# Routing between an attention stage and an expert stage: 22 of 24 chunks chosen early, per-tile row marks, other order of the tables

## The edit

- VectorE sums the partial logits straight out of PSUM; ScalarE's copy of them is gone, and `turn_x` now waits for the sum of the chunk before.
- The choice of the first 22 chunks (`EARLY`) is made by VectorE inside the last attention chunk, their rank matmuls ahead of the last `turn_x`; the last two chunks are chosen and ranked after it, and added.
- The first expert is worked out by itself, and its weights are loaded on that (`expert_0_ready`). The tables of tiles are made after `order`. GpSimd clears `xg` earlier.
- `row_hot` is made by 24 `tensor_scalar` compares with a float per partition, in place of 4 `tensor_tensor` compares; `col_hot` and `id_hot` are made in two halves.
- TensorE does 6 and 9 matmuls of a constant into an unused bank (`keep_busy`), after the rank matmuls and after those of `order`.
- The split of a gathered tile is signalled in two parts, so that TensorE can begin with the first.

```diff
+IDS = 2
+EARLY = NT - 2
+KEEP_CHOICE = 6
+KEEP_GATHER = 9
@@ SyncE
+            sp.wait_ge(expert_0_ready, 1)
+            first = sp.value_load(expert_0[0:1, 0:1], min_val=0, max_val=E - 1)
+            for q in range(EQ):
+                sp.dma_start(w_raw[:, q], w1[bass.ds(first, 1), q].rearrange("e p n -> (e p) n")).then_inc(raw_ld[q], 16)
             sp.wait_ge(experts_ready, 1)
             n_tiles = sp.value_load(tile_expert[0:1, NTE + 1:NTE + 2], min_val=FULL, max_val=NTE)
-            load(w1, 0, 0)
@@ GpSimd
-            pool.wait_ge(experts_ready, 1)
+            pool.wait_ge(chosen_ready, 2)
             nc.gpsimd.memset(xg[:], 0.0).then_inc(xg_zero, 1)
             pool.wait_ge(xg_zero, 1)
+            for h in range(IDS):
+                t = slice(h * NT // IDS, (h + 1) * NT // IDS)
+                at = NO_TOKEN // P - t.start
+                pool.wait_ge(cols_ready, h + 1)
+                nc.gpsimd.tensor_tensor(id_hot[:, t, 0, :], col_hot[:, t, :],
+                                        iota_b[:, at:at - NT // IDS:-1].unsqueeze(2).to_broadcast([P, NT // IDS, NG]),
+                                        ALU.mult).then_inc(chunk_ids, 1)
             for p in range(2):
                 pool.wait_ge(x_st[p], 16 * NT // 2)
-            n_tiles = pool.value_load(tile_expert[0:1, NTE + 1:NTE + 2], min_val=FULL, max_val=NTE)
...
             pool.wait_ge(order_ready, 1)
             gather(0)
+            pool.wait_ge(experts_ready, 1)
+            n_tiles = pool.value_load(tile_expert[0:1, NTE + 1:NTE + 2], min_val=FULL, max_val=NTE)
             gather(1)
@@ ScalarE
-                wait(act, lg_ready, g - 1)
                 for i in range(2):
-                    nc.scalar.activation(x_sb[p][:, :, i, :], ps_x[:, :, i * HALF:i * HALF + D], ACT.Copy)
-                last = nc.scalar.activation(part_lg[p][:], ps_x[:, :, PR:XW], ACT.Copy)
+                    last = nc.scalar.activation(x_sb[p][:, :, i, :], ps_x[:, :, i * HALF:i * HALF + D], ACT.Copy)
                 last.then_inc(x_ready, 1)
...
-            act.wait_ge(cols_ready, 1)
-            nc.scalar.activation(id_hot[:, :, 1, :], col_hot[:], ACT.Copy, scale=row).then_inc(ids_ready, 1)
+            for h in range(IDS):
+                t = slice(h * NT // IDS, (h + 1) * NT // IDS)
+                act.wait_ge(cols_ready, h + 1)
+                nc.scalar.activation(id_hot[:, t, 1, :], col_hot[:, t, :], ACT.Copy, scale=row).then_inc(row_ids, 1)
@@ VectorE
+            def sum_logits(g):
+                v.tensor_reduce(lg[:, bass.ds(g, 1), :], ps_x[:, :, PR:XW].rearrange("p a e -> p e a").unsqueeze(1),
                                 AX_X, ALU.add).then_inc(lg_ready, 1)
+            def highest(t, n):
+                per_tile = lambda x: x.unsqueeze(2).to_broadcast([P, n, E])
+                per_expert = lambda x: x.unsqueeze(1).to_broadcast([P, n, E])
+                then(v.tensor_tensor(lg[:, t, :], lg[:, t, :], bias_t[:, t, :], ALU.add))
+                then(v.tensor_reduce(top[:, t], lg[:, t, :], AX_X, ALU.max))
+                then(v.tensor_tensor(is_top[:, t, :], lg[:, t, :], per_tile(top[:, t]), ALU.is_equal))
+                then(v.tensor_tensor(is_top[:, t, :], is_top[:, t, :], per_expert(below_e), ALU.mult))
+            def choose(t, n):
+                then(v.tensor_reduce(best[:, t], is_top[:, t, :], AX_X, ALU.min))
+                v.tensor_tensor(chosen[:, :, t].rearrange("p e t -> p t e"), per_expert(below_e), per_tile(best[:, t]),
+                                ALU.is_equal).then_inc(chosen_ready, 1)
...
+                    if last_batch and c == NC - 1:
+                        steps[0] = 0
+                        dve.wait_ge(lg_ready, EARLY)
+                        highest(early, EARLY)
                     wait(dve, diagonal_0, g + 1)
...
+                    if last_batch and c == NC - 1:
+                        choose(early, EARLY)
                     if c or not first:
-                        sum_logits(g - 1, 1 - p)
+                        wait(dve, x_ready, g)
+                        sum_logits(g - 1)
...
+            then(v.tensor_tensor_scan(upto[:, 1:], one, ps_total, 0.0, ALU.mult, ALU.add))
+            v.tensor_tensor(early_n[:], before_late, before[:, :, 0], ALU.subtract)
+            v.tensor_tensor(place_e[:, :, early], before, rank[:, :, early], ALU.add)
+            dve.wait_ge(x_ps, NT)
+            sum_logits(NT - 1)
+            dve.wait_ge(lg_ready, NT)
+            highest(late, NT - EARLY)
+            choose(late, NT - EARLY)
+            dve.wait_ge(ranks_ps, 2)
+            then(v.tensor_tensor(count[:], early_n[:], ps_late, ALU.add))
...
+            for h in range(IDS):
+                t = slice(h * NT // IDS, (h + 1) * NT // IDS)
+                v.tensor_tensor(col_hot[:, t, :], iota_b[:, 0:NG].unsqueeze(1).to_broadcast([P, NT // IDS, NG]),
+                                col_b[:, t].unsqueeze(2).to_broadcast([P, NT // IDS, NG]), ALU.is_equal).then_inc(cols_ready, 1)
+            for t in range(NT):
+                last = v.tensor_scalar(row_hot[:, t, :], iota_b[:], row_f[:, t:t + 1], None, ALU.is_equal)
+                if (t + 1) % (NT // HOTS) == 0:
+                    last.then_inc(hots_ready, 1)
-            for h in range(HOTS):
-                part = slice(h * NT // HOTS, (h + 1) * NT // HOTS)
-                v.tensor_tensor(row_hot[:, part, :], iota_b[:].unsqueeze(1).to_broadcast([P, NT // HOTS, P]),
-                                row_b[:, part].unsqueeze(2).to_broadcast([P, NT // HOTS, P]), ALU.is_equal).then_inc(hots_ready, 1)
+            dve.wait_ge(ids_ps, 1)
+            then(v.tensor_scalar(tile_n[:], ps_id[:, 0, :], -float(P), float(NO_TOKEN), ALU.mult, ALU.add))
+            v.tensor_tensor(order[:], tile_n[:], ps_id[:, 1, :], ALU.add).then_inc(order_ready, 1)
             then(v.tensor_tensor(done[:], ...))      # the tables of tiles, now here
...
+            def tile_low(j):
+                wait(dve, xg_high, 2 * j + 1)
+                v.tensor_tensor(xg_lo[:, 0:2, :], bank[0].rearrange("p (k t) -> p k t", k=2), xg_hi[:, 0:2, :].bitcast(F32),
+                                ALU.subtract).then_inc(xg_split, 1)
+                wait(dve, xg_high, 2 * j + 2)
                 v.tensor_tensor(xg_lo[:, 2, :], ps_xg[2], xg_hi[:, 2, :].bitcast(F32), ALU.subtract).then_inc(xg_split, 1)
@@ TensorE
                 wait(pe, x_ready, g)
+                wait(pe, lg_ready, g)
...
+            def keep_busy(n):
+                for _ in range(n):
+                    pe.matmul(bank[6][:, 0:3 * P], ident, const[:, 0:3 * P], start=True, stop=True)
+            pe.wait_ge(chosen_ready, 1)
+            pe.matmul(ranks[:, :, 0:EARLY], causal_b[:], chosen[:, :, 0:EARLY], start=True, stop=True)
+            pe.matmul(ps_total.rearrange("p (e t) -> p e t", e=E), ones_b[:], chosen[:, :, 0:EARLY], start=True, stop=True).then_inc(ranks_ps, 1)
             turn_x(NT - 1, (NT - 1) % 2)
+            pe.wait_ge(chosen_ready, 2)
+            pe.matmul(ranks[:, :, EARLY:NT], causal_b[:], chosen[:, :, EARLY:NT], start=True, stop=False, skip_group_check=True)
+            for t in range(EARLY, NT - 1):
+                pe.matmul(ranks[:, :, NT - 1:NT], ones_b[:], chosen[:, :, t:t + 1], start=False, stop=True, skip_group_check=True)
+            for t in range(EARLY, NT):
+                last = pe.matmul(ps_late, ones_b[:], chosen[:, :, t], start=(t == EARLY), stop=(t == NT - 1))
+            last.then_inc(ranks_ps, 1)
+            keep_busy(KEEP_CHOICE)
             for t in range(NT):
...
             pe.matmul(bank[7][:, 0:FS * NG], ones_b[:], ...).then_inc(first_ps, 1)
+            keep_busy(KEEP_GATHER)
...
+                            if q == 0 and f == 0 and k == 2:
+                                wait(pe, xg_split, 2 * j + 2)
```

More of the change, by code:

```diff
@@ L114, in build @@
         last_tile = sb("last_tile", [P, 1], I32)
+        expert_0 = sb("expert_0", [P, 1], I32)
         mean = sb("mean", [P, FS])
@@ L120, in build @@
         logits = ExitStack()
-        sb("before_logits", [P, 2 * FFC * FW - 2 * NT * E - P], F32, logits)
+        sb("before_logits", [P, FFC * FW + FFC * FW // 2], F32, logits)
+        top = sb("top", [P, NT], F32, logits)
+        is_top = sb("is_top", [P, NT, E], F32, logits)
+        best = sb("best", [P, NT], F32, logits)
+        chosen = sb("chosen", [P, E, NT], BF16, logits)
+        upto = sb("upto", [P, 1 + E * EARLY], F32, logits)
+        early_n = sb("early_n", [P, E], F32, logits)
+        count = sb("count", [P, E], F32, logits)
+        over = sb("over", [P, E, FULL], F32, logits)
+        tiles = sb("tiles", [P, E], F32, logits)
+        tiles_upto = sb("tiles_upto", [P, E], F32, logits)
+        none = sb("none", [P, E], F32, logits)
+        expert_f = sb("expert_f", [P, 1], F32, logits)
+        done = sb("done", [P, NTE + 1, E], F32, logits)
+        done_n = sb("done_n", [P, NTE + 1], F32, logits)
+        moved = sb("moved", [P, NTE + 1], F32, logits)
```

(132 more changed lines are left out.)

## What the kernel has to compute

```python
state = w[None, :, :, None] * state + np.einsum('bhd,bhe->bhde', kt, vt)   # attention, per step
...
x = np.ascontiguousarray(attn_out.transpose(0, 2, 1, 3)).reshape(B * S, H * D)
logits = x @ w_gate + modality_bias[modality_id]
e_idx = np.argmax(logits, axis=1)
...
for e in range(E):
    mask = e_idx == e
    h = np.maximum(x[mask] @ w1[e], 0.0)
    out[mask] = gate_w[mask, None] * (h @ w2[e])
...
return (silu * val @ w_out).astype(np.float32)                             # dense layer
```

## The kernel as it stood

| what | value |
|---|---|
| time, median of 3 | 861.05 us (860.03 to 861.21) |
| time of the profiled execution | 858.51 us |
| its span | 856.7 us |
| TensorE busy | 809.5 us (94%) |
| VectorE, ScalarE, GpSimd busy | 353.0 (41%), 285.6 (33%), 157.8 us (18%) |
| chain that ended last | PE 88%, DVE 6%, issue 2%, DMA 1%, ACT 1% |
| granted TensorE clock, mean | 0.98 |

### One profiled run, no edit

The page is one execution under the profiler, slowest core; times in us unless marked ns, Lnnn a source line. Parts: engine busy times, 40 slices in busy tenths (PEclk is TensorE's granted clock), DMA queues, the critical chain, the costliest instruction groups (busy, mean ns, idle before and its releaser), DMA issues.

```text
span 856.7 us, 14691 instructions
## 1 busy us (share of the span) xinstructions
PE 809.5 (94%) x5219; PEld 743.3 (87%) x5219; DVE 353.0 (41%) x662; ACT 285.6 (33%) x678; POOL 157.8 (18%) x138
## 2 busy tenths in 40 slices
PE   4999994499999999998999999999999999999998
PEld 4898883399999999997889888988988898898888
DVE  8999996643325332234252144024214402420330
ACT  3676672343335343333222123023212212221320
POOL 7787670312222122221000000000000000000000
PEclk9999998599999999999999999999999999999999
DMA  8688861421226222112000100110010001000001
GB/s 251 204 260 246 243 193 47 165 94 64 80 74 218 92 71 76 67 56 71 0 2 19 56 1 0 39 35 0 18 55 0 0 37 37 0 18 19 1 0 38
DMA packets 29034, 63.15 MB, mean 74 GB/s; under 512 B 4786, under 2 KB 17358, under 8 KB 28992
## 3 DMA queue, kind: packets, MB, share of 16 engines
q1 hardware_dynamic: 24224, 52.71, 19.4%
q0 software_dynamic: 3584, 9.46, 3.4%
q10 hardware_dynamic: 1184, 0.45, 0.2%
HBM read 49.62 MB, written 14.56 MB: 75 GB/s over the span
## 4 chain that ended last, share of the span: by engine, by line
PE 88%; DVE 6%; issue 2%; DMA 1%; ACT 1%; POOL 0%; DVEq 0%; ACTq 0%; POOLq 0%
PE bank L1156 78%; PE bank L1078 2%; PE bank L1116 2%; PE bank L1088 2%; PE bank L1103 1%; PE bank L1111 1%; PE bank L1149 1%; DVE am L808 1%; PE bank L1197 1%; DMA turn_gate<-w_gate 1%; DVE rkt L795 1%; DVE am L826 1%; DVE row_hot L915 1%; DVE bonus L802 1%; DVE state L839 1%
## 5 line engine op out<-in xcount | busy, mean ns | idle before, releaser
L1156 PE MATMUL bank<-xn_hi,ffn_hi 128*128 128x512 f32 x432 | 168.9, 391 | 2.9 <-DVE xn_lo L1022 2.9
L1156 PE MATMUL bank<-xn_lo,ffn_hi 128*128 128x512 f32 x432 | 168.7, 391 | 0.0
L1156 PE MATMUL bank<-xn_hi,ffn_lo 128*128 128x512 f32 x432 | 168.6, 390 | 0.0
L1041 DVE TENSOR_TENSOR prod<-silu,bank 128x512 f32<-128x512 f32 x72 | 49.5, 687 | 281.5 <-ACT silu L724 281.5
L724 ACT ACTIVATE silu<-bank 128x512 f32<-128x512 f32 x72 | 43.1, 598 | 221.2 <-PE bank L1156 221.2
L1156 PEld LDWEIGHTS bank<-xn_hi,ffn_hi 128*128 128x128 f32 x432 | 81.5, 189 | 19.9 <-issue 3.1
L1156 PE MATMUL bank<-ffn_hi,hh 128*128 128x384 f32 x288 | 97.1, 337 | 0.0
L1156 PE MATMUL bank<-ffn_hi,hl 128*128 128x384 f32 x288 | 96.3, 335 | 0.0
L1156 PE MATMUL bank<-ffn_lo,hh 128*128 128x384 f32 x288 | 96.3, 334 | 0.0
L1156 PEld LDWEIGHTS bank<-xn_hi,ffn_lo 128*128 128x128 f32 x432 | 81.5, 189 | 17.0
L1156 PEld LDWEIGHTS bank<-xn_lo,ffn_hi 128*128 128x128 f32 x432 | 81.5, 189 | 16.9
(11 more groups left out here) (146 smaller groups left out, 1247.7 us busy)
## 6 DMA issues: line engine op xcount, KB each, us to landing
rk_in<-rk_t SPq DMA_DIRECT2D x24, 448.0 KB, 4.3
rkn_in<-rk_n SPq DMA_DIRECT2D x24, 384.0 KB, 4.7
ffn_raw<-ffn_w SPq DMA_DIRECT2D x12, 576.0 KB, 3.7
w_raw<-w SPq DMA_DIRECT2D x16, 384.0 KB, 4.6
y_in<-y_tok SPq DMA_DIRECT2D x6, 770.0 KB, 4.5
v_in<-v_n SPq DMA_DIRECT2D x24, 192.0 KB, 4.2
x_tok<-x_sb SPq DMA_DIRECT2D x24, 192.0 KB, 2.3
out<-o_sb SPq DMA_DIRECT2D x24, 192.0 KB, 1.8
```

The source lines that it names most:

```text
L1041: v.tensor_tensor(prod[f % 2][:], silu[f % 2][:], ps_v[f % 2], ALU.mult).then_inc(prod_ready, 1)
L1156: last = pe.matmul(dst, left[a], right[b2], start=first and n == 0, stop=end and n == 2)
```

## On the chip

Faster: a run takes 0.77% less time than it did.

The kernel takes 853.38 us (median of 4 runs, 852.37 to 855.04) against 860.54 us (median of 4, 858.73 to 861.21): a ratio of 0.9923, 95% interval 0.9902 to 0.9944, so a gain of 7.2 us with 4.8 to 8.4 us inside the interval. The forecast was 851.8 us, a gain of 9.2.

What follows compares the result with a forecast made beforehand. TensorE was taken to bound nearly the whole span except the routing's dependent chain. Gains of 4.5 + 2.4 - 0.3 + 0.6 + 2.0 = 9.2 us gave 851.8 us, range 849.0 to 855.5.

Steps and rivals of the forecast that it cites:

- Routing is the one stretch where TensorE is not the limit: From the last turn_x to the first expert product, 27.7 us with TensorE hardly working; shortening it shortens the kernel one for one.
- Choosing 22 chunks early and moving the tables: Between the last turn_x's end and col_hot: 10.3 us falls to an estimated 5.8, a gain of 4.5 us.
- The 24 small compares: Row marks: 5.08 us in four compares becomes 2.6 at 0.11 each, gaining 2.4; 0.3 may go to id_hot on GpSimd.
- The gather and its issue stay: Fetching the first tile after order: the gather's 3.28 us and its issue were taken as unchanged.
- The constant matmuls return 2.0 us of clock: Around the first tile: a low clock costs 1.5 us there and 0.8 in the transposes; about 2 should return.
- the milder danger: Nine constant matmuls run at the low clock and still occupy TensorE when the gather lands, giving 2 to 4 us back.
- The split of the gathered tile, signalled in two parts: At the first gathered tile, splitting in two parts gains 0.6 us.
- The strongest way to the other side: In attention, turn_x waits 0.5 us per chunk for VectorE's sum: 12 us lost, about 864 us; slower overall given 0.03.

## Review

### Why the prediction was right, and two terms of it were not

The main cause of the gain is the shorter dependent chain between the last attention matmuls (`turn_x`) and the column marks `col_hot`: 11.47 us before, 6.95 after. That is 4.52 of the 6.23 us by which the routing stretch, from the last `turn_x` to the transposes for the second tile, shrank in the traces (39.10 to 32.87). The measured medians differ by 7.2 us (4.8 to 8.4 within the interval). The last microsecond stays open, because the attention stage ahead varies by about 3 us between runs of kernels that share its code.

The time came out inside the range of 849.0 to 855.5 us, but the forecast gain of 9.2 us is nearer to the medians than to the 6.2 us of the stretch it was a sum for. That part is luck.

Step by step:

- **Routing is the one stretch where TensorE is not the limit, so what leaves the chain leaves the time.** Right. Behind it both kernels take the same within 0.3 us, and all eight traces of this case 680.0 to 680.4 us.
- **Choosing 22 chunks early and moving the tables gives 4.5 us.** Right, 4.52. The 5.8 us forecast from the end of the last `turn_x` to `col_hot` was 5.78, but it was an estimate without a sum of steps, so a hit this close is partly luck. With all chunks chosen again after the last attention matmuls, the piece grew by 2.78 us to 9.73. The other 1.74 is what that kernel left in place. It was not undone by itself, and by the rows it is made up of the tables moved behind `order` (1.28 us before, 144.63 to 145.91) and the logits summed straight from PSUM with ScalarE's copies out of the way (0.7), less 0.3 us for working out the first expert by itself.
- **The 24 small compares save 2.4 us on the row marks, less 0.3 for GpSimd.** Wrong: this is the step that failed. From the start of the column marks to `order` the kernel lost 0.42 us. I took 0.11 us per compare of 128 columns from two neighbours of 24 columns that started 0.08 us apart; undisturbed it takes 0.163 us, 3.91 us for the 24. And the 5.08 us of before were not all compare: three of its four instructions took about 0.945 us and one 2.55, while GpSimd was making `id_hot` from the column marks. The hold stayed with the new form. Two marks took 0.99 and 1.03 us in place of 0.24, and with `id_hot` moved to VectorE no mark took over 0.25 us and the 24 together 3.91 in place of 5.43. With the old compares put back in the kernel after, the marks took 5.07 us. The forecast put 0.3 us down to GpSimd; the hold is 1.5. The Trainium skill (SBUF — State Buffer, Who interferes with whom) says that a VectorE instruction with two SBUF inputs contends with a GpSimd instruction that reads SBUF, that one in a two-port mode contends with GpSimd as well, and that in that mode one of the two blocks for the whole of the other. The traces agree that there is a hold, 2.55 against 0.945 us for the old form and 1.03 against 0.24 for the new; which ports the compares used, they do not show. The Trainium skill (VectorE: DVE Perf Modes, The perf-mode tier table) has bf16 `tensor_scalar` at four times the base rate and `tensor_tensor` at twice, for 2,048 elements. Here that brought nothing at 128 columns an instruction: 3.91 us undisturbed, where four old compares at their undisturbed 0.945 us make at most 3.78.
- **The gather and its issue stay.** Nearly right: with no constant matmuls in the way, `order` to the transposes took 6.38 us against 6.70 before. Why it fell by 0.3 us was not tested.
- **The constant matmuls return 2.0 us of clock.** The clock's part was 2.22 us, more than forecast (transposes 1.53 to 0.67, first tile 10.26 to 8.90), but the net was less. With no constant matmuls at all the stretch was 1.45 us longer. The nine outlast the gather, and with seven the stretch shrank by 0.96 us. I had named this as the milder danger, with 2 to 4 us given back; it was about 1. The reason shows in the kernel after (us from the start, length, busy time and count of PE, PEld, DVE, ACT and POOL, clock, DMA share, GB/s). TensorE had no matmul for 3.85 us, from 147.25 to the first of `order` at 151.10, and from there the clock was at 0.50, the 1.2 GHz level. The nine constant matmuls begin at 154.45, and for more than 3 us they run at that level.

```profile
150.00:151.00 1.00, 0.00 (x0) 0.00 (x0) 1.00 (x6) 0.34 (x2) 0.26 (x1) 1.00 0.85 267
151.00:152.00 1.00, 0.57 (x7) 0.41 (x7) 1.00 (x7) 0.61 (x1) 0.00 (x0) 0.54 0.85 341
...
154.40:157.70 3.30, 3.30 (x8) 1.82 (x7) 2.32 (x10) 0.00 (x0) 1.35 (x2) 0.50 0.00 0
157.70:162.00 4.30, 4.30 (x14) 2.52 (x13) 2.97 (x4) 0.00 (x0) 1.25 (x1) 0.97 0.31 91
```

- **The split of the gathered tile, signalled in two parts, gives 0.6 us.** Right: 0.60, from the end of the transposes to the first product (1.40 us after, 2.00 before, by the chain's rows).
- **The strongest way to the other side, VectorE's sum holding each attention chunk, 12 us.** It happened in three of the 24 chunks, 1.6 us of waiting in all, the longest 1.0, where the kernel before had no such wait. No loss shows: the ten chunks around these waits took 50.77 us, against 51.02 before. In the kernels that share this attention the last `turn_x` starts between 137.35 and 140.64 us, against 137.25 in the one trace before, so a loss of some tenths of a microsecond is not excluded.

So the sum of 9.2 us came out at 6.2 in the traces: right to 0.1 us for the chain and the split, 2.5 too high for the marks (+2.1 forecast, -0.42 measured), 0.5 too high for the clock and the constant matmuls together (2.0 forecast; 2.22 less the 0.69 by which `order` to the transposes grew).

### What to carry to other kernels

Before costing a faster form of an instruction, look at the shortest and the longest of its kind in the trace: where one was held by another engine, the mean is too high for the form itself, and the new form can be held in the same way. Filler matmuls that keep the clock up are worth only what ends before the awaited data lands; count them at the low clock, and count them again after every saving ahead of them, since they swallow it: 0.38 us saved ahead of `order` moved the transposes no earlier with nine of them, and 0.31 us of it counted with seven.

### What the runs showed of the hardware

- VectorE is held up beside GpSimd. A 768-column compare took 2.55 us beside GpSimd's 2.44 us multiply and about 0.945 us without it; a 128-column one 1.03 us and 0.24 us. GpSimd's two 480-column multiplies took 0.99 and 1.28 us beside the 128-column compares and 1.27 and 1.70 us beside the 768-column ones.
- Independent `tensor_scalar` compares of 128 bf16 columns start 0.163 us apart, though each lasts 0.249 us.
- TensorE's clock was 1.00 from 150 to 151 us, 0.54 from 151 to 152 and 0.50 from 152 on, the 2.4 and 1.2 GHz levels, with no matmul from 147.25 to 151.10 ahead of it. It stayed at 0.50 through 154.40 to 157.70 us, which TensorE spent almost wholly on constant matmuls, and was 0.97 in the 4.30 us behind that.
